# Blocked attention inside a fused kernel: two heads per step with block-diagonal queries, nine score tiles, reciprocals through one transpose and memory

**Profiler page.** The page is one execution under the profiler, slowest core; times in us unless marked ns, Lnnn a source line. Parts: engine busy times, 40 slices in busy tenths (PEclk is TensorE's granted clock), DMA queues, the critical chain, the costliest instruction groups (busy, mean ns, idle before and its releaser), DMA issues.

```text
span 1106.8 us, 18528 instructions
## 1 busy us (share of the span) xinstructions
PE 1092.4 (99%) x6434; PEld 1027.2 (93%) x6434; DVE 509.7 (46%) x1035; ACT 439.8 (40%) x1061; POOL 230.2 (21%) x255
## 2 busy tenths in 40 slices
PE   8999999999999999999999999999999999999998
PEld 7899888988999999999999999889999999999997
DVE  7999999974223233232332232443333333333332
ACT  6999999974322121121121123532223222232212
POOL 4877555585400000000000004550000000000000
PEclk9999999999999999999999999999999999999999
DMA  7665555533200000000000002320000000000000
GB/s 171 152 156 128 128 123 121 116 98 107 95 1 1 1 1 1 1 2 1 1 1 1 1 20 77 105 77 16 14 1 29 1 29 0 0 28 0 29 1 28
DMA packets 111013, 51.47 MB, mean 47 GB/s; under 512 B 97968, under 2 KB 97968, under 8 KB 110960
## 3 DMA queue, kind: packets, MB, share of 16 engines
q1 hardware_dynamic: 110960, 50.73, 17.5%
HBM read 41.42 MB, written 4.72 MB: 42 GB/s over the span
## 4 chain that ended last, share of the span: by engine, by line
PE 95%; ACT 1%; DVE 1%; POOL 1%; DMA 1%; issue 1%; SPq 0%; ACTq 0%
PE ps_h L726 26%; PE ps_y L802 18%; PE ps_h L818 17%; PE ps_y L749 13%; PE ps_o L687 5%; PE ps_w L646 4%; PE ps_s L626 4%; PE ps_s L632 4%; PE ps_w L596 1%; PE ps_w L586 1%; PE ps_w L658 1%; PE ps_s L630 1%; POOL Wv L568 0%; DMA raw<-in_moe_w_val 0%; SPq L348 0%
## 5 line engine op out<-in xcount | busy, mean ns | idle before, releaser
L802 PE MATMUL ps_y<-Wo,Wg 128*128 128x512 f32 x648 | 161.6, 394 | 1.6 <-DVE Wg L1159 1.6
L1142 DVE TENSOR_TENSOR act_t<-ps_h,act_t 128x384 f32<-128x384 f32 x72 | 40.1, 558 | 263.4 <-ACT act_t L948 263.4
L993 ACT ACTIVATE act_t<-ps_h 128x384 f32<-128x384 f32 x96 | 47.2, 492 | 276.5 <-PE ps_h L818 274.2
L726 PE MATMUL ps_h<-x_hi,Wg 128*128 128x384 f32 x576 | 146.4, 335 | 2.9 <-POOL Wv L568 2.4
L1174 DVE TENSOR_SCALAR act_t<-act_t 128x384 f32<-128x384 f32 x96 | 37.2, 387 | 243.5 <-ACT act_t L993 243.5
L818 PE MATMUL ps_h<-x_hi,Wv 128*128 128x384 f32 x576 | 147.3, 336 | 0.0
L726 PE MATMUL ps_h<-x_hi,Wv 128*128 128x384 f32 x576 | 146.2, 334 | 0.4 <-issue 0.4
L749 PE MATMUL ps_y<-u_hi,Wo 128*128 128x384 f32 x576 | 146.2, 334 | 0.1
L802 PEld LDWEIGHTS ps_y<-Wo,Wg 128*128 128x128 f32 x648 | 120.3, 188 | 24.9 <-DVE Wg L1159 2.9
L948 ACT ACTIVATE act_t<-ps_h 128x384 f32<-128x384 f32 x72 | 35.4, 491 | 246.6 <-PE ps_h L726 246.6
L818 PEld LDWEIGHTS ps_h<-x_hi,Wv 128*128 128x128 f32 x576 | 105.9, 188 | 6.1
(11 more groups left out here) (99 smaller groups left out, 1965.9 us busy)
## 6 DMA issues: line engine op xcount, KB each, us to landing
k_nat<-in_k SPq DMA_DIRECT2D x64, 128.0 KB, 2.5
q_nat<-in_q SPq DMA_DIRECT2D x64, 128.0 KB, 2.7
raw<-in_moe_w_out SPq DMA_DIRECT2D x28, 256.0 KB, 2.7
o_sum<-o_both SPq DMA_DIRECT2D x31, 144.0 KB, 2.3
v_nat<-in_v SPq DMA_DIRECT2D x32, 128.0 KB, 2.3
raw<-in_moe_w_in SPq DMA_DIRECT2D x16, 256.0 KB, 2.4
out<-y_sb SPq DMA_DIRECT2D x5, 768.0 KB, 3.5
raw<-in_moe_w_gate SPq DMA_DIRECT2D x12, 256.0 KB, 2.9
```

Source lines behind the costliest of these rows:

```text
L726: last = pe.matmul(dst[:, 0:CH], in_cols(slots, part, kt, f), x, start=(kt == 0 and i == 0), stop=(kt == KD - 1 and i == 2))
L802: last = pe.matmul(ps_y[:, t * BANK:(t + 1) * BANK], g[f % NG][:, toks], w[part], start=(f == 0 and i == 0), stop=(f == NF2 - 1 and i == 2))
L993: act.activation(act_t[f % 2][:, :], ps_h[f % NG][:, 0:CH], ACT.Exp).then_inc(e_done, 1)
```

**Starting point.**

| | before |
|---|---|
| median of 3 runs | 1110.23 us (1108.17 to 1110.73) |
| span of the profiled execution | 1106.8 us |
| PE busy over the span | 1092.4 us (99%) |
| DVE busy | 509.7 us (46%) |
| ACT busy | 439.8 us (40%) |
| POOL busy | 230.2 us (21%) |
| granted TensorE clock | 9 tenths or more in all 40 slices |

**Task.**

```python
scores = scale * np.matmul(q, k.transpose(0, 1, 3, 2))      # q, k, v: (4, 8, 576, 64)
mask = block_i >= block_j                                   # blocks of 64 positions
scores = np.where(mask, scores, -1000000000.0)
scores = scores - np.max(scores, axis=-1, keepdims=True)
attn = np.exp(scores)
attn = attn / (np.sum(attn, axis=-1, keepdims=True) + 1e-09)
x = np.matmul(attn, v)                                      # then to (2304, 512)
x = (silu(x @ w_gate) * (x @ w_val)) @ w_out                # d_ff 1536
y = elu(x @ w_in) @ w_out                                   # d_ff 2048
```

**Modification.** Attention takes both heads of a pair at once. q and k of the two heads are loaded side by side, so one set of transposes serves both. q is stored block-diagonally: for each block of 64 positions a 128x128 tile with head 0 in one quadrant, head 1 in the opposite one, and zeros elsewhere. A score tile holds 64 queries of each head against the keys that the block may see, so no mask is needed; there are nine per pair, each of three products. Probabilities are transposed by tiles of 128 keys, with zero padding where a block ends in the middle of one. The output is taken out of PSUM in three copies per pair. The reciprocals of a pair are transposed once, written to memory and read back spread over 64 partitions per head. The start and the end of attention are re-ordered to match: gate weights one unit per pair, and the high parts of the first value weights made by ScalarE.

```diff
             def scores(n, par, i):
...
-                lhs = q_stack[h][:, i * P:(i + 1) * P]
-                if i < QT - 1:
-                    at = S_BANK[i] * BANK
-                    parts = [(at, 0, max(2 * P, (i + 1) * P))]
-                else:
-                    parts = [(S_LAST, 0, S - SPLIT_Q), (2 * BANK, S - SPLIT_Q, S)]
-                for at, k0, k1 in parts:
-                    cols = ps_s[:, at:at + k1 - k0]
-                    pe.matmul(cols, lhs, k_hi[h][:, k0:k1], start=True, stop=False)
-                    if i < QT - 1:
-                        m = at + i * P + BLOCK
-                        pe.matmul(ps_s[:, m:m + BLOCK], mask_rows[:, :], mask_value[:, :],
-                                  start=False, stop=False)
-                    last = pe.matmul(cols, lhs, k_lo[h][:, k0:k1], start=False, stop=True)
+                for b in GROUPS[i]:                 # (0,1) (2,3) (4) (5) (6) (7) (8)
+                    if b < NB - 1:
+                        parts = [(S_AT[b], 0, max(SPLIT_Q, keys(b)))]     # keys(b) = 64 * (b + 1)
+                    else:
+                        parts = [(S_AT[b], 0, S // 2), (S_AT[b] + S // 2, S // 2, S)]
+                    for at, k0, k1 in parts:
+                        out = ps_s[:, at:at + k1 - k0]
+                        pe.matmul(out, q_hi[par][:, b, :], k_hi[par][:, k0:k1], start=True, stop=False)
+                        pe.matmul(out, q_hi[par][:, b, :], k_lo[par][:, k0:k1], start=False, stop=False)
+                        last = pe.matmul(out, q_lo[par][:, b, :], k_hi[par][:, k0:k1], start=False, stop=True)
                 last.then_inc(s_done, 1)
...
+            def transpose_probs(n, i):
...
+                for b in GROUPS[i]:
+                    for j in range(key_tiles(b)):                         # key_tiles(b) = b // 2 + 1
+                        last = pe.transpose(dst[:, at:at + P], probs[b][:, j * P:(j + 1) * P], ident[:, :])
...
+            def transpose_rcp(n):
...
+                pe.transpose(w_cols("r", P), row_rcp[:, :], ident[:, :]).then_inc(rt_done, 1)
...
+            def period(n, par):                                           # TensorE
+                ending = isinstance(n, int) and n == PAIRS
+                scores(n, par, 0)
+                transpose_probs(n - 1, 5)
+                if ending:
+                    pe.wait_ge(w_split, NU0)
+                    pe.wait_ge(x_split, 1)
+                    gate(0, 0, 0)
+                transpose_probs(n - 1, 6)
+                if ending:
+                    gate(0, 0, 1)
+                scores(n, par, 1)
+                scores(n, par, 2)
+                transpose_k(n + 1)
+                scores(n, par, 3)
+                transpose_probs(n, 0)
+                outputs(n - 1, 1 - par, 0, True)
+                transpose_probs(n, 1)
+                transpose_rcp(n - 1)
+                outputs(n - 1, 1 - par, 1, True)
+                scores(n, par, 4)
+                transpose_tails(n + 1)
+                transpose_probs(n, 2)
+                transpose_q(n + 1)
+                scores(n, par, 5)
+                transpose_probs(n, 3)
+                scores(n, par, 6)
+                outputs(n, par, 0, False)
+                transpose_probs(n, 4)
+                outputs(n, par, 1, False)
...
+            def q_to_hi(n, par):                                          # ScalarE; VectorE's q_to_lo alike
...
+                for h in range(2):
+                    src = w_cols("q", FULL)[half(h), :].rearrange("p (b q) -> p b q", q=BLOCK)
+                    act.activation(q_hi[par][half(h), 0:NB - 1, half(h)], src, ACT.Copy, scale=SCALE)
...
+            def exps(n, par, b):
...
+                act.activation(probs[b][:, 0:keys(b)], ps_s[:, S_AT[b]:S_AT[b] + keys(b)], ACT.Exp,
+                               bias=neg_max[:, b:b + 1], accum_out=row_sum[par][:, b:b + 1]).then_inc(p_done, 1)
...
+            def store_rcp(n):                                             # SyncE
+                sp.wait_ge(w_out, emptied("r", n))
+                sp.dma_start(rcp_rows[n, :, :].rearrange("h (b p) -> b h p", p=BLOCK),
+                             rcp_t[0:NB, :].rearrange("b (h p) -> b h p", h=2)).then_inc(rcp_stored, 16)
+            def spread_rcp(n):
+                sp.wait_ge(rcp_stored, 16 * (n + 1))
+                for h in range(2):
+                    sp.dma_start(rcp_cols[half(h), :], rcp_rows[n, h:h + 1, :].to_broadcast([D, S]))
```

More of the change, by code:

```diff
@@ L78, in build_program @@
         raw = sb("raw", [P, NRAW, UNIT], FP32)
-        x_hi = [sb(f"x_hi{c}", [P, KD, CH], FP32R) for c in range(2)]
+        x_hi = [sb("x_hi0", [P, KD, CH], FP32R)]
+        o_scope = ExitStack()
+        o_both = sb("o_both", [P, 2, S], FP32, o_scope)
+        o_scope.close()
+        x_hi.append(sb("x_hi1", [P, KD, CH], FP32R))
         act_t = [sb(f"act_t{c}", [P, CH], FP32) for c in range(2)]
@@ L120, in build_program @@
[L120 to L126, removed]
+        k_nat = sb("k_nat", [P, QT - 1, 2, D], FP32, attn)
+        q_nat = sb("q_nat", [P, QT - 1, 2, D], FP32, attn)
@@ L180, in build_program @@
[L180 to L190, removed]
@@ L218, in pair_before @@
[L218 to L237, removed]
@@ L239, in prob_tile, with keys @@
[L239 to L245, removed]
+        S_AT = (0, SPLIT_Q, BANK, BANK + SPLIT_Q, 2 * BANK, 0, BANK, 0, 2 * BANK - S // 2)
+        GROUPS = ((0, 1), (2, 3), (4,), (5,), (6,), (7,), (8,))
+        NG_S = len(GROUPS)
+        def keys(b):
+            return (b + 1) * BLOCK
@@ new lines, in half, with other, here, periods @@
+        def half(h):
+            return slice(0, D) if h == 0 else slice(D, P)
+        def other(h):
+            return half(1 - h)
+        def here(n):
+            return not isinstance(n, int) or 0 <= n < PAIRS
+        def periods(engine, period):
+            period(-1, 1)
+            period(0, 0)
+            period(1, 1)
+            with engine.Fori(1, PAIRS // 2 - 1) as m:
+                period(2 * m, 0)
+                period(2 * m + 1, 1)
+            period(PAIRS - 2, 0)
+            period(PAIRS - 1, 1)
+            period(PAIRS, 0)
@@ new lines, in p_src, with p_dst @@
+        def p_src(i):
+            blocks = GROUPS[i]
+            tiles = sum(key_tiles(b) for b in blocks)
+            return w_cols(P_NAMES[i], tiles * P)
+        def p_dst(t, i):
+            if i == 0:
+                return t[:, EARLY:EARLY + 2, :]
+            if i == 1:
+                return t[:, EARLY:EARLY + 8, :].rearrange("p (j b) q -> p b j q", b=4)[:, 2:4, :, :]
+            b = GROUPS[i][0]
+            return t[:, 0:EARLY, :].rearrange("p (j b) q -> p j b q", b=5)[:, 0:key_tiles(b), b - 4, :]
@@ L411, in _ @@
-            pair(0)
-            pair(1, gates=(GUP, 2 * GUP), late_gates=(0, GUP))
-            for n in range(2, NU0 // GUP):
-                pair(n, (n * GUP, (n + 1) * GUP))
-            with sp.Fori(NU0 // GUP, PAIRS) as n:
-                pair(n)
-            load_units(NU0, NU0 + NRAW)
-            move(PAIRS - 2, 1)
-            load_units(NU0 + NRAW, NU0 + KD)
-            move(PAIRS - 1, 0)
-            load_units(NU0 + KD, len(units))
+                sp.dma_start(o_sum[half(h), :], o_both[other(h), h, :]).then_inc(lo_moved[h], 16)
@@ new lines, in _ @@
+            load_k(0)
+            load_tails(0)
+            load_q(0)
+            load_v(0)
+            for n in range(-1, PAIRS + 1):
+                if n + 2 < PAIRS:
+                    load_k(n + 2)
+                if n > 0:
+                    move(n - 1, 0)
+                    store_rcp(n - 1)
+                    move(n - 1, 1)
+                if n + 2 < PAIRS:
+                    load_tails(n + 2)
+                if n + 1 < NU0 + NRAW:
+                    load_units(n + 1, n + 2)
+                if n > 0:
+                    spread_rcp(n - 1)
+                if n + 2 < PAIRS:
+                    load_q(n + 2)
+                    load_v(n + 2)
@@ new lines, in split_v @@
+            def split_v(n):
+                gp.wait_ge(v_in, 48 * (n + 1))
+                at_least(gp, pv_done, 3 * (n - 1))
+                for h in range(2):
+                    hi = v_both[n % 2][:, h, :, half(h)]
+                    gp.tensor_scalar(hi, v_nat[:, h, :, :], 1.0, 0.0, ALU.mult, ALU.add).then_inc(v_hi_done, 1)
+                    gp.wait_ge(v_hi_done, 2 * n + h + 1)
+                    gp.tensor_tensor(v_both[n % 2][:, h, :, other(h)], v_nat[:, h, :, :], hi.bitcast(FP32),
+                                     ALU.subtract).then_inc(v_split, 1)
@@ L573, in _ @@
+            denominators(PAIRS - 1)
+            for u in range(NU0, NU0 + KD):
+                split_lo(u)
+            for u in range(NU0 + KD, len(gate_units + mlp1_units + mlp2_units)):
+                split_lo(u)
         @block.tensor
         def _(pe):
-            def ring_free(at):
-                at_least(pe, w_out, at - len(ps_w) + 1)
```

(173 more changed lines are left out.)

676 lines of the change are left out of this document (244 added, 432 removed).

**Estimate beforehand.** TensorE was taken to bound attention: 16 x 2.4 = 39 us saved, less 0.3 us a pair for waits and 3 us for a longer end, left about 31 us: 1079 us, 8 times in 10 between 1067 and 1099.

**Outcome.** The edit cost 7.9% of the run time.

The changed kernel takes 1197.58 us (median of 4 runs, 1197.04 to 1197.81) against 1110.36 us before: a ratio of 1.0787, 95% interval 1.0771 to 1.0802, so 87 us slower. The profiled execution spans 1196.0 us against 1106.8.

The account below looks back on a forecast made before the run.

Parts of the forecast that it names:

- the work of the two engines: Attention loop, per pair: ScalarE falls from 13.5 to 11.6 us, VectorE to about 11 us, both fitting behind TensorE.
- 0.3 us a pair for waits between three nearly full engines: Attention loop: an allowance of 0.3 us a pair, taken off TensorE's gain, for TensorE, ScalarE and VectorE waiting on each other.
- TensorE's estimated 12.2 us: Attention loop: TensorE's output products 3.7, transposes 4.1 and scores 4.5 us sum to 12.2 us a pair, against 14.64 before.
- The strongest way to slower: Attention loop: ScalarE and TensorE wait for each other in fixed order, 15 us a pair, 1120 us; slower given 0.06.
- the end of attention: After the last pair: 3 us longer, for two successive reciprocal transfers and a step of a pair instead of a head.
- the reciprocals' way through memory: End of attention: the last reciprocals take two transfers one after the other, one reason for the 3 us allowed there.
- TensorE's added score columns: Attention scores, per pair: columns rise from 7,936 to 9,792 but mask products go; 4.5 us against some 5.1 before.
- the gain of 31 us: Whole kernel: TensorE's 39 us less waits and a longer end leaves about 31 us, so 1079 us; faster given 0.92.

**Why the prediction was wrong.**

The main cause of the measured 87 us: in the changed kernel ScalarE and VectorE work in turns. Each maximum stands in VectorE's list between the same two splits as its exponential in ScalarE's list, so again and again a high part, a low part, a maximum and an exponential each wait for the one before on the other engine. In 129 us of the loop ScalarE stood still 52.4 us for maxima, and VectorE 35.3 us for high parts of probabilities. A pair takes 19.75 us, although ScalarE has only 11.55 us of work in it and VectorE 10.97. With ScalarE's list alone re-ordered, the same instructions on the same data took 1134.27 us, 63 us less; with VectorE's alone re-ordered 1143.23, 54 us less; with both re-ordered, and one weight load moved, 1122.09, so 75 of the 87 us, some 6 of them from the load. And the kernel before, with its VectorE list put in turns with ScalarE's in the same way, went to 1295.31 us.

Point by point:

- Right: the work of the two engines. ScalarE was put at 11.6 us a pair and VectorE at about 11; the windows of one pair show 11.55 and 10.97.
- Wrong, the step that failed: the prediction let TensorE set the pace and allowed "0.3 us a pair for waits between three nearly full engines". The sums of work were compared engine by engine, and the largest was taken for the pair. Between TensorE's estimated 12.2 us and the measured 19.75 lie 7.5 us a pair, 25 times that term. The order in which each engine takes its steps was not laid side by side: before, VectorE's list had its maxima up to two tiles ahead of ScalarE's exponentials; after, a maximum and its exponential stand between the same splits.
- The strongest way to slower that the prediction named was an interlock in the fixed order, but between TensorE and ScalarE, at 15 us a pair and a chance of 6%. It was ScalarE and VectorE, and it cost 4.75 us a pair more than that.
- Mis-sized: the end of attention, put at 3 us, took 12.0 (from the first gate product to the first output product 25.9 us instead of 13.9). Some 6 of them come from one weight load that stands behind the last reciprocals in SyncE's queue: with it issued earlier this stretch took 19.7 us and the kernel 1191.80. One reason given for the 3 us, the reciprocals' way through memory, was worth about 2.5: with it left out the stretch took 23.4 us, and that may in part be the same load going out sooner. What else makes up the 12 us was not traced.
- Not the cause in the changed kernel: TensorE's added score columns (with the third score product left out, 1196.11 us) and the way of the reciprocals through memory (without it, 1195.51 us).
- Not found: the gain of 31 us. The best order tried is still 12 us slower than the kernel before and takes 14.90 us a pair, and not some 12.5. In that run the longest waits of ScalarE are for GpSimd's folds (13.3 us in 129 us), and of VectorE for ScalarE's high parts (23.7 us), and its chain of waits has moves of output halves (11.4% of 120 to 200 us) and the reciprocals' read from memory (10.2%) on it. Whether another order, a smaller share of GpSimd, or reciprocals without their way through memory would shorten it was not tried.
- Not confirmed: TensorE's 12.2 us a pair. In the best order tried it was busy 17.92 of 20 us at full clock, some 13.4 us in a pair of 14.90, so the estimate may be low by up to 1.2 us.

The Trainium skill, "PSUM — Partial Sum Buffer", section "Engine vs sequencer instructions", says that the queues of ScalarE and VectorE are strictly first in, first out. The trace agrees: scores that were complete at 202.30 us had their maximum taken at 205.73, behind a low part that waited for ScalarE.

The Trainium skill, "Perfetto Trace Analysis", section "Identifying the Most-Contended Engine", tells to optimise the most occupied engine first, and to judge TensorE for this by the FLOPs it gets done (MFU) and its share of weight loads, not by the busy share of its products. Here that would have misled: in 20 us of the slow loop TensorE has the highest share either way, 13.12 us of weight loads and 14.80 us of products against ScalarE's 11.60 us, and taking a third of its score products away, each with its weight load, gave 1.5 us.

**What to carry to other kernels.**

Where several engines hand tiles to each other in fixed lists, the sum of work of the fullest engine is only a lower bound. Write the lists of two engines side by side and follow one tile: if every step of one stands right behind its partner's step on the other, the time of a round is nearer the sum of both than the larger. Here a pair took 19.75 us, where the work of ScalarE and VectorE is 22.5 us in sum and 11.55 us for the larger; in the old kernel put in turns it took 26.4 us, against 27.5 and 13.9 us of work in the same kernel before the lists were changed. Let the producer of a hand-over run a tile ahead, put work that is ready in front of work that must wait, and re-check the order after any change that halves the number of rounds; then look for short steps that sit early in a list and depend on a slow engine.

**What the runs showed of the hardware that was not expected.**

TensorE's granted clock fell to its lower level inside the loop, and not only at its end. The windows of the changed kernel show a mean of 0.91 over 200 to 220 us. In that stretch, after waits of 1.22 and 2.29 us, the clock was 0.50 from 211.5 to 212.2 us, which is 1.2 GHz, and score products of 256 columns started 0.21 us apart (209.86, 210.07, 210.28) against 0.12 us apart at 205.4 us. At the end, after 8.19 us without a product, the clock stood at 0.50 from 337 to 340 us. With VectorE's maxima moved ahead (1143.23 us) the mean clock of the run was 0.992 instead of 0.967, so here the low clock followed from the waits. What it cost by itself was not measured.
